# First routing: logits started ahead of the last pair's outputs, 64 moving columns for 128, three banks for two

**Trace summary.** How to read it: one execution, slowest core, us unless ns; L and a number is a source line. 1 busy time by engine, 2 the same in 40 slices (tenths; PEclk the granted TensorE clock), 3 DMA queues, 4 the chain that set the end, 5 groups by cost and what they waited for, 6 DMA issues and landing times.

```text
span 931.5 us, 19364 instructions
## 1 busy us (share of the span) xinstructions
PE 790.3 (85%) x5803; PEld 720.6 (77%) x5804; DVE 510.3 (55%) x1446; ACT 259.2 (28%) x605; POOL 421.7 (45%) x575
## 2 busy tenths in 40 slices
PE   2899999886577787778999999963999999999995
PEld 2788888765566676778999999952798888888994
DVE  7789887356776666673456666565232222222321
ACT  3111211000000000004566666671333333233331
POOL 5465565164300000013688877644063567608541
PEclk9999998795555555558999999995999999999998
DMA  4756664579411111251345555425456866753220
GB/s 120 212 182 208 198 184 152 169 169 343 142 68 68 62 39 68 66 177 50 97 161 164 168 171 171 145 78 181 141 154 192 265 206 206 220 149 100 101 84 1
DMA packets 73971, 135.80 MB, mean 146 GB/s; under 512 B 14919, under 2 KB 56272, under 8 KB 72146
## 3 DMA queue, kind: packets, MB, share of 16 engines
q1 hardware_dynamic: 54786, 92.66, 32.0%
q0 software_dynamic: 9600, 35.85, 12.4%
q10 hardware_dynamic: 9552, 6.89, 2.9%
HBM read 98.11 MB, written 15.34 MB: 122 GB/s over the span
## 4 chain that ended last, share of the span: by engine, by line
PE 62%; DVE 18%; issue 8%; POOL 3%; DMA 3%; ACT 3%; SPq 1%; DVEq 0%; POOLq 0%; ACTq 0%
PE bank L1444 9%; PE bank L1446 8%; PE bank L1445 8%; PE bank L1408 5%; PE bank L1421 4%; PE bank L1471 3%; PE bank L1371 3%; PE bank L1472 2%; PE bank L1473 2%; PE bank L1562 2%; DMA mlstm_arena<-in_o_gate 2%; PE bank L1290 2%; PE bank L1314 2%; DVE routing_arena L1018 1%; PE bank L1544 1%
## 5 line engine op out<-in xcount | busy, mean ns | idle before, releaser
L1444 PE MATMUL bank<-w_hi,hT_hi 128*128 (+1 forms) x440 | 140.6, 320 | 6.5 <-DVE hT_lo L1112 3.4
L1445 PE MATMUL bank<-w_lo,hT_hi 128*128 (+1 forms) x440 | 136.6, 311 | 0.0
L1446 PE MATMUL bank<-w_hi,hT_lo 128*128 (+1 forms) x440 | 136.4, 310 | 0.0
L754 POOL TENSOR_TENSOR w_lo<-w_raw,w_hi 128x320 fp32r<-128x320 f32 x128 | 109.0, 880 | 17.8 <-ACT w_hi L486 16.7
L696 POOL DMA_INDIRECT routing_arena<-x_rows,routing_arena x24 | 23.3, 972 | 195.4 <-DVE routing_arena L1100 174.5
L723 POOL TENSOR_TENSOR w_lo<-w_raw,w_hi 128x256 fp32r<-128x256 f32 x128 | 94.6, 770 | 29.2 <-DMA w_hi<-w_raw 26.0
L1444 PEld LDWEIGHTS bank<-w_hi,hT_hi 128*128 128x128 f32 x440 | 82.7, 188 | 9.1 <-issue 9.1
L1445 PEld LDWEIGHTS bank<-w_lo,hT_hi 128*128 128x128 f32 x440 | 82.8, 188 | 0.0
L1446 PEld LDWEIGHTS bank<-w_hi,hT_lo 128*128 128x128 f32 x440 | 82.7, 188 | 0.0
L1187 DVE TENSOR_TENSOR xT_lo<-bank,xT_hi 128x256 fp32r<-128x256 f32 x31 | 13.2, 425 | 112.0 <-ACT xT_hi L558 112.0
L1112 DVE SCALAR_TENSOR_TENSOR hT_lo<-bank,hT_hi 128x384 fp32r<-128x384 f32 x64 | 35.7, 558 | 69.3 <-ACT hT_hi L501 67.4
(11 more groups left out here) (264 smaller groups left out, 1916.7 us busy)
## 6 DMA issues: line engine op xcount, KB each, us to landing
w_raw<-in_moe_w SPq DMA_DIRECT2D x16, 1280.0 KB
w_raw<-in_moe_w SPq DMA_DIRECT2D x16, 1024.0 KB
w_hi<-w_raw POOLq DMA_DIRECT2D x8, 1280.0 KB, 7.2
w_raw<-in_moe_w SPq DMA_DIRECT2D x32, 256.0 KB
w_hi<-w_raw POOLq DMA_DIRECT2D x8, 1024.0 KB, 6.8
mlstm_arena<-in_q SPq DMA_DIRECT2D x64, 120.0 KB
tokens<-in_moe_w2t SPq DMA_DIRECT2D x8, 768.0 KB, 4.2
turn_arena<-in_moe_w2t SPq DMA_DIRECT2D x8, 768.0 KB, 4.4
```

The lines of the kernel that those rows point to most:

```text
L754: last = nc.gpsimd.tensor_tensor(w2_part(w2_lo, n)[:, k, :], w2_raw[:, k, :], w2_part(w2_hi, n)[:, k, :], ALU.subtract)
L1444: T.matmul(dst, a_hi, b_hi, start=first, stop=False)
L1445: T.matmul(dst, a_hi, b_lo, start=False, stop=False)
L1446: return T.matmul(dst, a_lo, b_hi, start=False, stop=last)
```

**Old kernel.**

| | before |
|---|---|
| median of 3 runs | 935.69 us (933.83 to 939.97) |
| profiled execution: time, span | 933.74 us, 931.5 us |
| TensorE busy, share of the span | 790.3 us, 85% |
| VectorE / GpSimd busy | 510.3 us (55%) / 421.7 us (45%) |
| mean granted TensorE clock of the span | 0.856 |
| granted clock, 150 to 170 / 170 to 176 / 176 to 180 / 180 to 196 us | 0.95 / 0.50 / 0.74 / 1.00 |
| TensorE's last output product of the last pair ends | 166.3 us |
| first logits transpose / last logits read by VectorE | 168.78 / 206.05 us |
| phase 0 of the routing loop, 207.9 to 241.9 us | 34.0 us |
| a later phase (347.9 to 374.5 us) | 26.6 us |
| GpSimd subtracts for expert 0's weights | 193.36 to 208.4 us |
| GpSimd subtracts for expert 1's weights | 224.12 to 240.2 us |
| SyncE issues the stores of the tokens | 209.48 to 230.9 us |
| first constant of the routing issued / first weights issued | 168.76 / 174.32 us |

**Reference program.**

```python
def reference(**kwargs):
    ...
    attn_out = _attn_ref(**attn_kwargs)            # (B, H, S, D) = (4, 8, 768, 40)
    x = attn_out.transpose(0, 2, 1, 3).reshape(B * S, H * D)   # 3072 tokens x 320
    x = _moe_ref(x=x, **moe_kwargs)
    return _moe2_ref(x=x, **moe2_kwargs)

def _moe_ref(x, w_gate, w1, w2):
    N, D = x.shape; E = w_gate.shape[1]            # 3072, 320, 8
    cap = N // E
    logits = x @ w_gate
    order = np.argsort(-logits.flatten())
    for idx in order:                              # greedy, every expert takes cap tokens
        tok, e = idx // E, idx % E
        if assigned[tok] >= 0 or counts[e] >= cap:
            continue
        assigned[tok] = e; counts[e] += 1
    for e in range(E):
        mask = assigned == e
        out[mask] = np.maximum(x[mask] @ w1[e], 0.0) @ w2[e]
    return out
```

**Patch.** The number of moving columns in a logits product, `GV`, is 64 in place of 128. The turned blocks use three banks (0, 1, 4) and three slots of `xl`. The first four blocks are turned, and two multiplied, ahead of TensorE's output products of the very last pair; a block waits only for the outputs of its own batch; and a product follows its transposes by two blocks in place of one. VectorE takes its copies of the first blocks between its work for the last two pairs. SyncE's loads of the routing constants no longer wait for the last outputs; the weights still do.

```diff
-GV = 128
+GV = 64
...
+        turn_bank = [bank[0], bank[1], bank[4]]
...
             load_w2t(0, 0)
-            sp.wait_ge(y_done, NP + 2)
             sp.dma_start(emb[:, :], t["moe2_expert_emb"]).then_inc(ld_emb, 16)
...
             for n in range(2 * E):
+                if n == 0:
+                    sp.wait_ge(y_done, NP + 2)
...
-            for k in range(PPB - 2, PPB):
-                scales(B - 1, k)
-                output(B - 1, k)
...
-                    V.tensor_copy(xl[:, g % 2, 0:2, :], bank[g % 2][:, 0:256].rearrange("p (k t) -> p k t", k=2)).then_inc(lx_done, 1)
-                    V.tensor_copy(xl[0:KP[2], g % 2, 2, :], bank[g % 2][0:KP[2], 256:384]).then_inc(lx_done, 1)
+                turned = turn_bank[g % BPE]
+                V.tensor_copy(xl[:, g % BPE, 0:2, :], turned[:, 0:256].rearrange("p (k t) -> p k t", k=2)).then_inc(lx_done, 1)
+                V.tensor_copy(xl[0:KP[2], g % BPE, 2, :], turned[0:KP[2], 256:384]).then_inc(lx_done, 1)
...
+            scales(B - 1, PPB - 2)
             logits_copies(0)
+            logits_copies(1)
+            output(B - 1, PPB - 2)
+            logits_copies(2)
+            logits_copies(3)
+            scales(B - 1, PPB - 1)
+            output(B - 1, PPB - 1)
+            for g in range(4, G):
+                logits_copies(g)
...
-            for k in range(PPB):
-                pair_step(B - 1, k, k < PPB - 1, k < PPB - 2)
+            for k in range(PPB - 1):
+                pair_step(B - 1, k, True, k < PPB - 2)
...
+            def turn1(g):
+
+                pe.wait_ge(lx_done, 2 * (g + 1))
+                pe.wait_ge(y_done, PPB * (g // NC + 1) + 2)
+                transposed(turn_bank[g % BPE], tokens[:, g, :]).then_inc(lt_ready, 1)
+
+            def logits(g):
+
+                pe.wait_ge(lx_done, 2 * (g + 1) + 2 * BPE)
+                for k in range(KT):
+                    w = k * E
+                    last = T.matmul(bank[2][:, g * E:g * E + GV], xl[0:KP[k], g % BPE, k, :], wg[0:KP[k], w:w + GV],
+                                    start=(k == 0), stop=(k == KT - 1))
+                last.then_inc(lm_done, 1)
+
+            pe.wait_ge(decay_done, 4 * NP + 2)
+            pe.wait_ge(probs_done, NQ * NP + 4)
+            turn1(0)
+            turn1(1)
+            logits(0)
+            turn1(2)
+            logits(1)
+            turn1(3)
+            attend(B - 1, PPB - 1, 0, NC)
+            for g in range(4, G):
+                turn1(g)
+                logits(g - 2)
...
+            logits(G - 2)
+            logits(G - 1)
```

More of the change, by code:

```diff
@@ L808, in _ @@
             link, mark, need = chain.link, chain.mark, chain.need
-            for s_, n_ in ((qs_done, 3), (decay_done, 2), (state_done, 2), (apart_done, 4), (lx_done, 2),
+            for s_, n_ in ((qs_done, 3), (decay_done, 2), (state_done, 2), (apart_done, 4), (lx_done, 2 * BPE),
                            (x_done, 1), (yb_done, BPE), (xl3_done, KT), (hl3_done, 2), (hl_done, 2), (route3_done, 1), (w1t_ready, 1)):
@@ L940, in emb_columns, with logits_copies @@
                 V.tensor_copy(eg[0:KP[2], 2 * E:KT * E], bank[3][0:KP[2], 2 * E:KT * E]).then_inc(embT_done, 1)
[L942 to L952, removed]
-                    V.tensor_copy(xl[:, g % 2, 0:2, :], bank[g % 2][:, 0:256].rearrange("p (k t) -> p k t", k=2)).then_inc(lx_done, 1)
-                    V.tensor_copy(xl[0:KP[2], g % 2, 2, :], bank[g % 2][0:KP[2], 256:384]).then_inc(lx_done, 1)
+            def logits_copies(g):
+                if g == G // 3:
+                    emb_squares()
+                if g == G // 2:
+                    emb_scale()
+                if g == G - 4:
+                    emb_columns()
+                dve.wait_ge(lt_ready, g + 1)
+                dve.wait_ge(lm_done, g + 1)
+                turned = turn_bank[g % BPE]
+                V.tensor_copy(xl[:, g % BPE, 0:2, :], turned[:, 0:256].rearrange("p (k t) -> p k t", k=2)).then_inc(lx_done, 1)
+                V.tensor_copy(xl[0:KP[2], g % BPE, 2, :], turned[0:KP[2], 256:384]).then_inc(lx_done, 1)
             def over_e(a):
@@ L982, in _ @@
             lg = bank[2][:, 0:G * E].rearrange("p (g e) -> p e g", e=E)
+            scales(B - 1, PPB - 2)
             logits_copies(0)
+            logits_copies(1)
[6 more added lines that the diff above has]
+                logits_copies(g)
             dve.wait_ge(ld_route, NROUTE)
-            dve.wait_ge(lm_done, G + 2)
+            dve.wait_ge(lm_done, G + BPE)
             link(V.tensor_copy(logit[:, :, :], lg))
@@ L1261, in _ @@
             T = nc.tensor
-            for s_, n_ in ((o_ready, 2), (u_ready, 2), (lm_done, 2), (yb_ready, 1), (h_ready, 1)):
+            for s_, n_ in ((o_ready, 2), (u_ready, 2), (lm_done, BPE), (yb_ready, 1), (h_ready, 1)):
                 pe.sem_inc(s_, n_)
@@ L1364, in transposed @@
                 return last
-            def logits(p):
-                def product(g):
-                    pe.wait_ge(lx_done, 2 * (p * G + g + 1) + 2)
-                    for k in range(KT):
[L1370 to L1386, removed]
@@ L1388, in _ @@
-            pe.wait_ge(y_done, NP + 2)
-            logits(0)
+            def turn1(g):
[9 more added lines that the diff above has]
+                last.then_inc(lm_done, 1)
@@ new lines, in _ @@
+            pe.wait_ge(decay_done, 4 * NP + 2)
[10 more added lines that the diff above has]
+                logits(g - 2)
+                if g == G - 6:
+                    pe.wait_ge(emb_ready, 1)
+                    for k in range(KT):
+                        last = T.transpose(bank[3][0:KP[k], k * E:(k + 1) * E], emb[:, k * 128:k * 128 + KP[k]], ident[0:E, 0:E])
+                    last.then_inc(embT_ready, 1)
```

**Estimate beforehand.** TensorE was taken as the bound between the last pair and the routing loop. The sum was 11.5 us gained, less 4 and less 0.5, so 7 us: 928.5 us, with a range of 922.5 to 935.5 us.

**After the run.** The edit saved 0.91% of the run time.

| | before | after |
|---|---|---|
| median, first series | 936.72 us (12 runs) | 930.92 us (12 runs) |
| median, second series | 935.82 us (23 runs) | 931.02 us (12 runs) |

The ratio is 0.9909, with a 95% interval of 0.9882 to 0.9935, in the first series and 0.9934 (0.9901 to 0.9967) in the second: the change makes the kernel 0.7 to 0.9% faster by these, and 0.5 to 0.6% by the medians of all executions. The ratios leave out the executions over 1.5% above the fastest of their kernel, among them the profiled one of the first series, which took 1145.18 us. The profile of after is therefore that of the second series (span 927.5 us).

A forecast was written before the change was run, and what follows sets the result against it.

The forecast's parts named there:

- The idle stretch: Before the last outputs are written: turning and products fill TensorE's 2.49 us of idleness, gaining 2.5 us.
- The clock: Between last pair and routing loop: with no gap, TensorE's clock stays full for most of it, gaining up to 4 us.
- Narrower products: Logits products: six records at 64 columns take 0.66 us, 0.2 us less for each of 24 blocks, 4.8 us.
- The stage as a whole: Between last pair and routing loop: gains and a little at the ends start the loop 11 to 12 us earlier.
- Time given back in the loop: Routing loop: about 9 us of expert 0's subtracts fall into it, at 0.46 us lost per us, 4 us back.
- A wait for the next part of `w2t`: Phase 1 of the loop: reached about when this load lands, which may cost 1 us more.
- The other side: Logits stage: 64-column products keep the clock at half, 23 us back, about 945 us; slower by over 1% had chance 0.06.

**Why the prediction was right, term by term.**

The forecast was 928.5 us, 7 us less than before. Measured were 930.9 and 931.0 us, 5 to 6 us less. Two misses partly cancelled: the stage gave 2 us less than forecast, and the routing loop lost 1 us less. The main cause is the one that was named: TensorE, which bounds the stage between the attention and the routing loop, no longer waits 2.5 us for the last outputs, and because it no longer waits, its clock no longer drops to half for the first blocks. With 128 columns put back into the changed kernel, the stage (from the third last pair's outputs to the read of the logits) takes 41.5 us instead of 48.5, 7.0 us less, with products as long as before. With the early blocks (four turned and two multiplied ahead of the last pair's output products) taken out of that version as well, it takes 48.6 and 47.1 us in two profiles.

- **The idle stretch, 2.5 us.** Right: a wait of 2.49 us became waits of 0.52 and 0.20 us.
- **The clock, up to 4 us.** Right: full from 160 to 198 us where the kernel before had half from 168 to 178. What is left of the 7.0 us after the wait is about 4.5 us. The five profiles with early blocks and 128 columns all show 41.5 us to a hundredth or two. Without early blocks, with 128 columns, the half clock lasted 6.8, 10.2, 10.2 and 13.7 us in four profiles (read from windows of 0.5 us), and the stage took 47.1, 48.5, 48.6 and 51.7 us; the last has a wait of 0.91 us for VectorE besides. The early blocks take away this scatter as well.
- **Narrower products, 4.8 us.** Mis-sized by half. The estimate was 0.66 us for six records, taken from ten records of 82 columns of another shape and order; measured were 0.76 us, 0.10 less than with 128 columns, 2.4 us for 24 blocks. The ten records took 0.109 us each, less than the 0.127 us of the narrower ones; no run shows why. Reading one product's price off another's was the step that was off.
- **The stage as a whole, 11 to 12 us.** It is 9.4 us: 7.0 for the gap and the clock, 2.4 for the columns.
- **Time given back in the loop, 4 us, by GpSimd's subtracts.** Right as a mechanism, and close in size: phases 0 and 1 of the loop take 3.5 us longer than before. As forecast, the last outputs come 3.1 us later and expert 0's subtracts end 2.4 us earlier, counted from the third last outputs; 7.3 us of them lie in the loop, and not 9, since the stage shrank by less. Taking expert 1's subtracts out of the loop shortened phase 0 from 35.96 to 28.96 us, 0.44 us for each of the 16 us; moving expert 0's ahead of the loop took 2.5 us off the two phases. VectorE's operations with two inputs take up to 1.07 us beside the subtracts and 0.36 without.
- **A wait for the next part of `w2t`, up to 1 us.** It did not come: the loads were issued at 230.73 us, and no wait of TensorE for them stands among its waits. The lengthened phase 1 (28.0 us) has the last 2.6 us of expert 1's subtracts beside it.
- **The other side, 945 us, if narrow products keep the clock at half.** It did not happen in the changed kernel's profile, but the danger was real and is the most useful finding. With 64 columns alone put into the kernel before, the time was 950.35 us, 1.5% slower: the clock fell 1.4 us behind the wait for the last outputs and stayed at half for the rest of the stage, 50 us, though TensorE was not idle in them. The block then took 2.19 us, as the prediction's 2.2 us had it. Dropping only the early blocks from the changed kernel gave 948.1 us in the same way; with 128 columns that version was at 930.0 and 931.9 us. And with 8 columns in the changed kernel the clock fell in spite of the early blocks, and the time was 939.7 us.

So the two halves of the change are not two gains. The narrow columns are worth 2.4 us in the stage and about 1 us at the start of phase 2, and lose 15 to 18 us if the clock is once down; in these profiles the early blocks are what keeps it up. With 128 columns and the early blocks the medians are 930.0 and 928.0 us, not above those with 64 (930.9 and 931.0). The best version tried has 128 columns, the early blocks and the first raw weights loaded ahead of the last outputs: 925.75 us.

What stays open is how much of the 5 to 6 us the early blocks make in the whole time. At 128 columns the ratios to the kernel before are 0.9937 and 0.9920 with them, and 0.9942 and 0.9974 without, with intervals that overlap. Without them the stage is no shorter than before by more than 1.5 us in two profiles, and yet the medians lie 2 to 5 us below the kernel before. The scatter of the attention and of the moment of the clock's return could make that, but no run shows it. So the 7 us are shown for the stage, by the traces, and only in part for the kernel.

Whether the changed kernel sometimes loses the clock within its 64-column blocks is not settled either, but there are signs of it. In the profile of the execution that took 1145.18 us the granted clock was 0.65 from 20 us on, for a reason that no run shows, and it fell to half in the middle of the 64-column blocks, with TensorE never idle; a block went from 1.48 to 2.20 us:

```profile
216.00:226.00 10.00, 10.00 (x62) 8.96 (x63) 6.09 (x19) 0.20 (x1) 1.18 (x3) 0.65 0.80 241
226.00:232.00 6.00, 6.00 (x27) 5.34 (x27) 2.94 (x14) 0.00 (x0) 1.77 (x3) 0.51 1.18 329
232.00:252.00 20.00, 20.00 (x85) 17.53 (x85) 5.55 (x21) 0.00 (x0) 14.86 (x20) 0.50 0.67 152
```

And of the changed kernel's other 24 executions four took 939 to 943 us at a mean granted clock of 0.838 to 0.843, whereas the 24 of the same kernel with 128 columns put back took 934.8 us at most, at 0.852 or more. No trace shows what happened in those four.

**What to carry to other kernels.**

Before shortening what each TensorE instruction moves, look at the granted clock on both sides of the next wait: here an idle stretch of some 2.5 us dropped it to half, products of 128 columns had it back after 7 to 14 us and products of 64 not within 50 us, and a saving of 0.1 us a product turned into a loss of 0.9 us a block. Fill the wait first, with work that does not depend on what is waited for, and only then narrow. And when a stage before a latency-bound loop gets shorter, count what background work of GpSimd now falls beside VectorE's two-input operations in the loop, and start that work earlier by the same amount.

**What the runs showed of the hardware that was not expected.**

- Records of fp32 products on TensorE, weights of 128 columns loaded for each: 0.143 us each with 128 moving columns and 0.127 us with 64 at full clock (0.86 and 0.76 us for six). At half clock six take 1.58 us with 128, 1.36 us with 64 and 1.18 us with 8 columns.
- A half clock (1.2 GHz instead of 2.4) that does not end: 176 to 225 us in the kernel before with 64 columns, TensorE busy 24.00 of 24 us in the window from 200 us. With 128 columns it lasted 6.8 to 13.7 us in four profiles. The Trainium skill, page "TensorE: Matmul & The Clock Gate", section "What's actually happening", says that the throttled state is the default and that activity releases it; with 128 columns the trace agrees; with 64 it shows TensorE busy without a gap in the records and the clock at half all the same.
- The clock also dips in the attention, in one execution more than in another. In the kernel before one 20 us window of it has 0.83, in the version without early blocks and with 128 columns none:

```profile
140.00:160.00 20.00, 20.00 (x127) 18.34 (x126) 16.33 (x35) 2.71 (x6) 11.45 (x19) 0.83 0.54 176
```

The same window without early blocks and with 128 columns:

```profile
140.00:160.00 20.00, 18.24 (x135) 16.63 (x135) 16.55 (x38) 4.75 (x9) 11.50 (x19) 1.00 0.59 180
```

The third last outputs come at 157.5 us in the first and at 153.9 us in the second. That is the scatter of several microseconds between executions against which a change of 0.7% has to be measured.
